# Routing logits as eight more columns of the second feed-forward matrix, with that product formed on the chip

### What is the reference?

```python
def _moe_ref(x, w_in, w_out):
    h = x @ w_in                                # 3072x320 @ 320x2048
    g = np.maximum(0.01 * h, h)
    return (g @ w_out).astype(np.float32)       # @ 2048x320

def _moe2_ref(x, w_gate, w1, w2):               # x: the result of _moe_ref
    logits = x @ w_gate                         # 320x8
    expert_idx = np.argmax(logits, axis=1)
    ...
    for e in range(E):
        xe = x[expert_idx == e]
        ye = np.maximum(xe @ w1[e], 0.0) @ w2[e]
        ...                                     # scaled by the softmax weight of e
```

### Which lines change?

The gate matrix is multiplied into the second feed-forward matrix once, in the start-up section: each of 16 blocks of 128 rows of `w_out` is turned on TensorE (`fold_turn`), copied out (`fold_in`), and multiplied with the gate matrix (`fold`). The 128x8 results are split into high and low parts and stand as columns 320 to 327 of `wout`, so that every `down` matmul has 328 columns instead of 320 and its sum holds the logits. `turn_x2`, `gate` and the copy between them are gone from all 12 pieces. The weights no longer pass through staging tiles: each matrix lands whole in the place where later tiles stand, among them the low parts of the other matrices; `w_out` is split first, and the first `up` waits for all parts.

```diff
-                        mm = nc.tensor.matmul(ps[:, OO + s, 0:DM], hT[y][:, i % 2, h, s * P:s * P + P],
+                        mm = nc.tensor.matmul(ps[:, OO + s, 0:DM + E], hT[y][:, i % 2, h, s * P:s * P + P],
                                               wout[x][:, 2 * i + h, :], ...
-        def turn_x2(pe, m):
-            pe.wait_ge(x2_out, m + 1)
-            for j, kn in enumerate((P, P, K3)):
-                for s in range(2):
-                    at = 2 * P * (j % 2) + s * P
-                    mm = nc.tensor.transpose(ps[0:kn, OO + j // 2, at:at + P], x2[:, s, j * P:j * P + kn], ident[:])
-            mm.then_inc(x2_turned, 1)
-
-        def gate(pe, m):
-            pe.wait_ge(x2T_out, m + 1)
...
-            for s in range(2):
-                for j, kn in enumerate((P, P, K3)):
-                    mm = nc.tensor.matmul(ps[:, OO + 1, 2 * P + s * E:2 * P + s * E + E], x2T[m][0:kn, j, s * P:s * P + P],
-                                          wgate[0:kn, j, :], start=(j == 0), stop=(j == 2))
-            mm.then_inc(lg_made, 1)
+        def fold_turn(pe, g):
+
+            if g % 2 == 0:
+                pe.wait_ge(out_landed[g // 2], 16)
+            if g:
+                pe.wait_ge(fold_out, g)
+            raw_ = raw_out[:, 2 * g:2 * g + 2, 0:DM]
+            for h in range(2):
+                for j in range(2):
+                    nc.tensor.transpose(ps[:, OO, 2 * P * j + h * P:2 * P * j + h * P + P], raw_[:, h, j * P:j * P + P], ident[:])
+                mm = nc.tensor.matmul(ps[halves[h], OO + 1, 0:P], raw_[:, h, 2 * P:DM], ident[:], start=True, stop=True)
+            mm.then_inc(fold_turned, 1)
+
+        def fold(pe, g):
+            pe.wait_ge(fold_out, g + 1)
+            if g == 0:
+                pe.wait_ge(gate_in, 64)
+            for h in range(2):
+
+                to = ps[:, HH + h, g * E:g * E + E]
+                for j in range(2):
+                    nc.tensor.matmul(to, fT[g % 2][:, 2 * P * j + h * P:2 * P * j + h * P + P], wgate[:, j, :],
+                                     start=(j == 0), stop=False)
+                mm = nc.tensor.matmul(to, fT[g % 2][halves[h], 4 * P:5 * P], wgate[halves[h], 2, :], start=False, stop=True)
+            mm.then_inc(fold_made, 1)
+
+        def fold_in(act, g):
+            act.wait_ge(fold_turned, g + 1)
+            if g >= 2:
+                act.wait_ge(fold_made, g - 1)
+            nc.scalar.copy(fT[g % 2][:, 0:5 * P], two(OO)[:, 0:5 * P]).then_inc(fold_out, 1)
...
@@ TensorE, start-up, ahead of join_y1(0)
             turn_r(0, 1)
+            fold_turn(pe, 0)
+            for g in range(1, NS):
+                fold_turn(pe, g)
+                fold(pe, g - 1)
+            fold(pe, NS - 1)
             join_y1(0)
...
@@ TensorE, loop
-                if dense:
-                    turn_x2(pe, m)
                 if n + 2 < NCH:
                     turn_w(n + 2, 1)
                 turn_x(pe, n)
-                if dense:
-                    gate(pe, m)
...
@@ ScalarE, start-up
             wa_in(0)
-            load_part(act, 0)
-            load_part(act, 1)
+            act.wait_ge(ld_b, 64)
             load_gate()
-            two_parts(0)
-            two_parts(2)
+            for i in range(NF // OD):
+                load_out(act, i)
             wa_in(1)
             act.wait_ge(init, NINIT)
             bks_in(0)
+            for i in range(5):
+                load_in(act, i)
             gn_in(0)
             r_in(0)
-            two_parts(4)
-            act.wait_ge(init, NINIT)
+            for g in range(0, 5):
+                fold_in(act, g)
             turned_blocks(act, 0)
+            for g in range(5, NS):
+                fold_in(act, g)
+            act.wait_ge(fold_made, NS)
+            nc.scalar.copy(gate_cols(0), folded).then_inc(fold_high, 1)
+            for c in range(NF // FO):
+                part_high(c)
             join_y2(0)
```

More of the change, by code:

```diff
@@ L91, in fused @@
         lw = sb("lw", [P, SUB, SUB])
-        lp = sb("lp", [P, (SUB - 1) * (SUB - 1)])
+        lp = u0[:].rearrange("p i e -> p (i e)")[:, 0:(SUB - 1) * (SUB - 1)]
         mask = sb("cmask", [P, C])
@@ L100, in fused @@
         pm = bk[:].rearrange("p (y o q) t -> p y o q t", y=2, o=2)
-        win = [fb("win_high", [P, 2, F1], F32R), fb("win_low", [P, 2, F1], F32R)]
-        wrest = [fb("wrest_high", [P, F1 // 2], F32R), fb("wrest_low", [P, F1 // 2], F32R)]
-        wout = [fb("wout_high", [P, NF, DM], F32R), fb("wout_low", [P, NF, DM], F32R)]
+        W_TILES = (("win", [P, 2, F1]), ("wrest", [P, F1 // 2]), ("wout", [P, NF, DM + E]))
+        high_tiles = [fb(name + "_high", shape, F32R) for name, shape in W_TILES]
+        with ExitStack() as landing:
+            raw_in, raw_rest, raw_out = [landing.enter_context(nc.sbuf_tensor(name + "_raw", shape, F32, side="right"))
+                                         for name, shape in W_TILES]
+        win, wrest, wout = [[high_, fb(name + "_low", shape, F32R)] for high_, (name, shape) in zip(high_tiles, W_TILES)]
         wgate = fb("wgate", [P, 3, E])
+        with ExitStack() as folding:
+            fT = [folding.enter_context(nc.sbuf_tensor("fT%d" % x, [P, 6 * P], F32, side="right")) for x in range(2)]
         xT = [fb("xT_high", [P, 3, 2 * P], F32R), fb("xT_low", [P, 3, 2 * P], F32R)]
@@ L109, in fused, with place @@
         x2 = fb("x2", [P, 2, DM])
[L111 to L123, removed]
+        FO, OD = 2, 4
+        parts = [("out", f, FO) for f in range(0, NF, FO)]
+        parts += [("in", j, 1024 * h) for j in range(2) for h in range(2)] + [("rest", 0, 0)]
+        def place(c, x):
             kind, i, n = parts[c]
-            stage = stages[0 if c % 2 == 0 else 1 if kind == "in" else 2]
             if kind == "in":
-                return stage, lambda x: win[x][:, i, n:n + 1024]
+                return (*win, raw_in)[x][:, i, n:n + 1024]
             if kind == "rest":
-                return stage, lambda x: wrest[x][:]
-            return (stage[:, 0:n * DM].rearrange("p (f n) -> p f n", n=DM), lambda x: wout[x][:, i:i + n, :])
+                return (*wrest, raw_rest)[x][:]
+            return (*wout, raw_out)[x][:, i:i + n, 0:DM]
         most = fb("most", [P, 1])
@@ L161, in fused @@
         pads, ti_loaded, t_stored = sem("pads"), sem("ti_loaded"), sem("t_stored")
-        w_part = [sem("w_part_even"), sem("w_part_odd"), sem("w_part_even_late"), sem("w_part_odd_late")]
+        out_landed = [sem("out_landed%d" % i) for i in range(NF // OD)]
+        in_landed = [sem("in_landed%d" % i) for i in range(5)]
         gate_in, w_high, w_low = sem("gate_in"), sem("w_high"), sem("w_low")
@@ L166, in fused @@
         h_made, hT_out, h_used = sem("h_made"), sem("hT_out"), sem("h_used")
-        x2_out, x2_stored, x2_turned, x2T_out, lg_made, lg_out = (sem("x2_out"), sem("x2_stored"), sem("x2_turned"),
-                                                                  sem("x2T_out"), sem("lg_made"), sem("lg_out"))
+        x2_out, x2_stored, lg_out = sem("x2_out"), sem("x2_stored"), sem("lg_out")
+        fold_turned, fold_out, fold_made = sem("fold_turned"), sem("fold_out"), sem("fold_made")
+        fold_high, fold_low = sem("fold_high"), sem("fold_low")
         NINIT, NPAD, NZERO = 22, 4, 5
@@ L212, in up @@
             if m == 0 and i == 0:
-                pe.wait_ge(w_low, 5)
+                pe.wait_ge(w_low, len(parts))
             if i == 0:
@@ L232, in down @@
             if i == 0:
-                pe.wait_ge(w_low, len(parts))
                 if m:
                     pe.wait_ge(lg_out, m)
+                else:
+                    pe.wait_ge(fold_low, 1)
             for s in range(2):
@@ L242, in down @@
             mm.then_inc(h_used, 1)
-        def turn_x2(pe, m):
-            pe.wait_ge(x2_out, m + 1)
-            for j, kn in enumerate((P, P, K3)):
-                for s in range(2):
-                    at = 2 * P * (j % 2) + s * P
-                    mm = nc.tensor.transpose(ps[0:kn, OO + j // 2, at:at + P], x2[:, s, j * P:j * P + kn], ident[:])
-            mm.then_inc(x2_turned, 1)
-        def gate(pe, m):
-            pe.wait_ge(x2T_out, m + 1)
-            if m == 0:
-                pe.wait_ge(gate_in, 48)
-            for s in range(2):
-                for j, kn in enumerate((P, P, K3)):
-                    mm = nc.tensor.matmul(ps[:, OO + 1, 2 * P + s * E:2 * P + s * E + E], x2T[m][0:kn, j, s * P:s * P + P],
-                                          wgate[0:kn, j, :], start=(j == 0), stop=(j == 2))
-            mm.then_inc(lg_made, 1)
+        def fold_turn(pe, g):
[9 more added lines that the diff above has]
+            mm.then_inc(fold_turned, 1)
@@ L262, in turned_blocks @@
+        def fold_in(act, g):
[3 more added lines that the diff above has]
+            nc.scalar.copy(fT[g % 2][:, 0:5 * P], two(OO)[:, 0:5 * P]).then_inc(fold_out, 1)
+        folded = ps[:, HH:HH + 2, 0:NS * E].rearrange("p h (g e) -> p g h e", e=E)
```

(66 more changed lines are left out.)

### What did one profiled run look like?

How to read it: one execution, slowest core, us unless ns; L and a number is a source line. 1 busy time by engine, 2 the same in 40 slices (tenths; PEclk the granted TensorE clock), 3 DMA queues, 4 the chain that set the end, 5 groups by cost and what they waited for, 6 DMA issues and landing times. The chain is left out here.

```text
span 1207.8 us, 43924 instructions
## 1 busy us (share of the span) xinstructions
PE 1116.9 (92%) x19715; PEld 888.2 (74%) x19715; DVE 687.6 (57%) x1118; ACT 385.8 (32%) x598; POOL 231.6 (19%) x248
## 2 busy tenths in 40 slices
PE   3488999999999999999999999999679999999996
PEld 3477989998989899898989989888654444444443
DVE  5648667666767576676767586533254444444441
ACT  1314233342424243323324242322203333333331
POOL 7334111111102011111111010100011222222221
PEclk8657999999999999999999999999869999999998
DMA  8344323242404133332324040305690110111100
GB/s 139 76 77 90 47 55 52 45 63 42 65 8 82 23 59 47 57 50 53 54 45 62 13 73 6 58 3 223 154 359 19 32 31 31 34 34 34 34 26 5
DMA packets 106160, 74.20 MB, mean 61 GB/s; under 512 B 76590, under 2 KB 95281, under 8 KB 105970
## 3 DMA queue, kind: packets, MB, share of 16 engines
q0 software_dynamic: 11696, 34.42, 15.4%
q1 hardware_dynamic: 90370, 33.87, 11.7%
q10 hardware_dynamic: 3904, 3.06, 1.0%
HBM read 58.73 MB, written 13.24 MB: 60 GB/s over the span
## 5 line engine op out<-in xcount | busy, mean ns | idle before, releaser
L325 DVE SCALAR_TENSOR_TENSOR hraw<-hraw 128x512 f32<-128x512 f32 x96 | 66.3, 691 | 152.3 <-ACT hraw L293 152.3
L293 ACT COPY hraw<-cps 128x512 f32<-128x512 f32 x96 | 56.2, 585 | 276.8 <-PE cps L226 276.8
L1799 PE MATMUL ey_ps<-w,ehT 128*64 x448 | 126.9, 437 | 2.1 <-DVE ew2b L1885 2.1
L239 PE MATMUL cps<-wout_high,hT_high 128*128 128x320 f32 x384 | 128.5, 335 | 0.1
L1801 PE MATMUL ey_ps<-ew2b,ehT 128*64 128x320 f32 x448 | 126.9, 437 | 0.0
L239 PE MATMUL cps<-wout_low,hT_high 128*128 128x320 f32 x384 | 118.6, 309 | 0.4 <-issue 0.4
L239 PE MATMUL cps<-wout_high,hT_low 128*128 128x320 f32 x384 | 118.6, 309 | 0.0
L222 PE MATMUL cps<-xT_high,win_high 128*128 128x256 f32 x384 | 110.9, 289 | 4.5 <-DVE xT_low L1085 2.6
L1799 PEld LDWEIGHTS ey_ps<-w,ehT 128*64 128x64 f32 x448 | 61.9, 138 | 67.9 <-issue 19.6
L222 PE MATMUL cps<-xT_high,win_low 128*128 128x256 f32 x384 | 108.2, 282 | 0.0
L222 PE MATMUL cps<-xT_low,win_high 128*128 128x256 f32 x384 | 108.0, 281 | 0.0
(11 more groups left out here) (239 smaller groups left out, 2440.2 us busy)
## 6 DMA issues: line engine op xcount, KB each, us to landing
w<-in_moe_w SPq DMA_DIRECT2D x8, 1280.0 KB, 14.2
w<-in_moe_w SPq DMA_DIRECT2D x8, 1024.0 KB, 13.4
wa<-in_w POOLq DMA_DIRECT2D x12, 320.0 KB, 7.9
wa<-in_a POOLq DMA_DIRECT2D x12, 320.0 KB, 8.2
bk<-in_b POOLq DMA_DIRECT2D x24, 160.0 KB, 5.0
bk<-in_k POOLq DMA_DIRECT2D x24, 160.0 KB, 5.2
rv<-in_r POOLq DMA_DIRECT2D x24, 160.0 KB, 4.4
rv<-in_v POOLq DMA_DIRECT2D x24, 160.0 KB, 5.2
```

Source lines behind the costliest of these rows:

```text
L239: mm = nc.tensor.matmul(ps[:, OO + s, 0:DM], hT[y][:, i % 2, h, s * P:s * P + P], wout[x][:, 2 * i + h, :], start=(i == 0 and h == 0 and ( ...
L293: nc.scalar.copy(hraw[:, i % 2], ps[:, HH:HH + 2, 0:2 * P]).then_inc(h_raw, 1)
L325: nc.vector.scalar_tensor_tensor(out=hraw[:, i % 2], in0=h, scalar=SLOPE, in1=h, op0=ALU.mult, op1=ALU.max).then_inc(h_leaky, 1)
L1799: nc.tensor.matmul(y_ps[halves[0], s % 2, 0:DM], hT[:, half, f, 0:HT], wt["w2"][:, bass.ds(e, 1), half * 4 + f, :], start=first, stop=last)
```

### What were the times without the change?

| what | value |
|---|---|
| time, median of 3 runs | 1204.42 us (1201.53 to 1205.26) |
| time of the profiled execution | 1209.56 us |
| span of the profiled execution | 1207.8 us |
| TensorE matmuls busy | 1116.9 us, 92% of the span |
| VectorE busy | 687.6 us, 57% |
| ScalarE busy | 385.8 us, 32% |
| GpSimd busy | 231.6 us, 19% |

### Did it help?

Run time went up by 1.8%.

The changed kernel is slower: 1228.92 us as the median of four runs (1225.39 to 1229.28), beside 1204.84 us for the kernel before (four runs). The ratio is 1.0181, with a 95% interval of 1.0148 to 1.0214. The profiled execution has a span of 1227.6 us, 19.8 us longer than before; the profiled execution before was 4.7 us above its median, which is why the traces differ by less than the medians. I forecast no change.

A forecast was written before the change was run, and what follows sets the result against it. In the loop TensorE was taken as the engine never idle, but only just, soon waiting for VectorE. Loop and end gain 7 us, the start-up loses 8: 1 us slower, 1205 us, range 1192 to 1217 us.

The forecast's parts named there:

- I forecast no change: Whole kernel: the sum is 1 us slower, 1205 us; chance of within 0.3% was 0.30.
- at the rates of the loop a group takes 2.5 to 2.7 us: Start-up, TensorE: each group of transposes, turning and gate matmuls runs at loop rates, all eight about 21 us.
- the first join near 68 us: Start-up: after the eight groups on TensorE, the first join starts near 68 instead of 57.02.
- 0.82 for six transposes: Loop, TensorE: each pass loses six transposes, 0.82 us, beside gate matmuls of 1.78 us.
- and not 3: Start-up: TensorE may reach the groups 3 us earlier, since ScalarE no longer waits there for staged weights.
- A busier TensorE holds its clock: Start-up, behind the first join: one of two reasons why about 3 us come back.
- About 3 us come back behind it: Start-up, behind the first join: about 3 us regained, leaving 8 us lost.
- GpSimd disturbs VectorE less: Start-up, behind the first join: the other reason why about 3 us come back.
- little of the 2.5 us per pass could be kept: Loop: TensorE gains about 0.6 us per pass before waiting for VectorE; 6 us over ten passes, the eleventh about 2.5.
- 7 forecast for both together: Loop and end of the last piece together give 7 us, the end counted as 1.5 us.
- forecast from 3.4: Loop: eight more columns cost about 3.4 ns per matmul, 3.9 us in all, 3 us after the hidden quarter.
- The rival that I named: Loop: more slack in the wait for VectorE, each pass keeps 2 us, time 1192 us; chance of faster 0.32.

### Why was the prediction wrong: the start-up was sized at a clock that TensorE did not have?

**The main cause.** The new product of the second feed-forward matrix with the gate matrix runs on TensorE in the start-up, one group behind the other, ahead of the first join of the triangular blocks, and everything of the first piece waits behind that join. It started at 90.08 us instead of 57.02. With only one of the eight groups computed, the join was back at 57.40 us, the kernel took 1201.19 us, and the ratio to the kernel before was 0.9925 instead of 1.0181. The eight groups took 42.4 us, from 47.68 to 90.08, and TensorE was granted half its clock, 1.2 GHz, for nearly all of it: 5.43 us a group. The row holds up a second queue as well. ScalarE issues the loads of the turned blocks, which the join needs, behind its first five copies of the new product, at 68.02 us; with one group it was 52.43:

```profile
68.02 1.85 ACTq L292 DMA_DIRECT2D ti<-td_dram  x4
```

So the product can't be put behind the join on TensorE alone; ScalarE's order would have to change with it. That was not tried.

**The step that failed: "at the rates of the loop a group takes 2.5 to 2.7 us", and so all eight about 21 us.** I had the right place and the right mechanism, a row of work in a gap too short for it, but sized it with durations from the loop, where the granted clock is 0.99 and TensorE runs at 2.4 GHz. The page before already showed otherwise: in its third slice, 60 to 90 us, the clock is at five tenths with TensorE eight tenths busy. I forecast the first join near 68 us (67.6 by the terms of the sum), and it started 22.5 us later. That explains the miss in the traces, where 19.8 us more stand against 1 forecast: 22.5, less 3 that came back behind the join beyond the forecast. Three parts make up the 22.5. With one matmul of 512 columns added per group, whose result nobody reads, a part of the row ran at full clock; a group took 3.07 us there without the added matmul. Eight of them are 24.6 us instead of 21: 3.6 us. At full clock the turns of a group, four transposes and two turning matmuls, took 1.46 us where I had 0.82 for six transposes; why was not tested. The other 42.4 - 24.6 = 17.8 us are the clock, but for a wait of 0.8 us for the first copy. And TensorE reached the first group at 47.68 us, 2 us before the gap of the kernel before began and not 3: 1.1 us.

**"A busier TensorE holds its clock" was wrong.** TensorE was busy for 30.00 of the 30 us between 60 and 90 us, and its granted clock was 0.50. An uninterrupted row of the gate multiplications alone, with the turns of seven groups left out, stayed at 0.50 as well from 53 us to its end at 73.42, at 2.95 us a group. Two matmuls of 512 columns in each of seven groups brought the clock of that stretch to 0.89, and the first join moved by 0.05 us although at least 12.7 us of work had been added. So in these runs the clock differed with the matmuls that TensorE was given while it was busy throughout. The Trainium skill, "TensorE: Matmul & The Clock Gate", Part 1, says that "the default state is throttled, and activity releases the throttle"; if activity is read as the busy share of the profile, this trace disagrees (30.00 of 30 us busy, clock 0.50; in the row without the turns 10.00 of 10, clock 0.50), and the measurement decides. What keeps the clock down here was not isolated; the runs show only that adding matmuls of 512 columns raised it, one per group for a part of the row and two per group for most of it.

**"About 3 us come back behind it" was too low, and half of its reason failed.** From the first join to the first low part of the turned rows the kernel needed 54.1 us before and 48.1 after, so 6 us came back. The run with one group needed 48.0 as well (57.4 to 105.4), so this belongs to the rest of the change, the new landing and splitting of the weights, and not to a TensorE that was kept busy. The other reason, that GpSimd disturbs VectorE less, is visible. Three records of VectorE's inversion took 1.27, 1.17 and 1.49 us before and 0.16, 0.20 and 0.30 after; each of the long ones ended within 0.15 us of a splitting instruction of GpSimd, like this one:

```profile
104.00 1.54 POOL L449 TENSOR_TENSOR wout_low<-hraw,wout_high 128x640 fp32r<-128x640 f32 x1 [1.22 <-ACT wout_high L873]
104.16 1.49 DVE L1024 TENSOR_TENSOR lp<-lw,la 128x81 f32<-128x81 f32 x1
```

After, one record is held so, the first, for 1.58 us. The inversion took 12.95 us before and 11.09 after: about 2 of the 6 us. The multiply of the new state on VectorE, 2.85 us before and 1.01 after, is no explanation: with the gate multiplications of all eight groups and the turns of one it took 2.92, and the stretch was 47.8 us all the same. Where the other 4 us come from stays open.

**The loop was right.** I held that little of the 2.5 us per pass could be kept, since TensorE would soon stand and wait for the low part that VectorE makes after its inversion. Between the first and the last of these low parts the kernel took 715.8 us before and 709.3 after: 6.5 us gained, and about 1 more at the end of the last piece, against 7 forecast for both together. The idle time ahead of the first matmul of a piece grew from 4.5 to 16.0 us, of which 12.5 end with that low part. The eight more columns cost 3 ns per matmul, as forecast from 3.4. The rival that I named, more slack in most passes and 1192 us, did not come: no pass-wise slack of 2 us shows, and even without seven of the eight groups the kernel gained only 9 us.

### What carries over to other kernels?

A product that is moved out of a loop into the start-up has to be priced with the durations of the start-up: look at the granted clock of the stretch where it will run, and at what waits behind it in the same queue, before multiplying counts by durations of the loop. Here TensorE was busy for all of 30 us at half its clock, so the busy share alone did not tell the rate. A gap of 7.45 us does not hide 42 us of work, and a saving in the loop is worth only the slack up to the next engine that the loop waits for, here 6.5 us of some 28 us of removed TensorE work.

### What did the runs show of the hardware that was not expected?

TensorE ran matmuls of 8 and 128 columns without a gap in the profile for 30 us and was granted 0.50 of its clock throughout. Adding fourteen matmuls of 512 columns, 1.82 us a pair at full clock, raised the granted clock between 60 and 90 us to 0.89 and left the end of the whole stretch where it was, at 90.13 us against 90.08. With one such matmul in each group the same execution showed both levels, 1.00 from 53 to 67 us and 0.50 from 70 to 89, with the same mix of instructions in both; what ended the full clock there stays open.
